# Linear recurrence, expert attention and two MLP mixers in one Trainium2 kernel: query and key products moved earlier in their steps, keys doubled by fewer copies, first loads and the first block's steps reordered

## The chip, the cores and the metric

The kernel runs on one core of one Trainium2 chip. Its time is the device time of one execution in microseconds (us). Of the kernel before three executions were timed; the median counts.

## The reference, cut to what matters

```python
B, H, S, D = 4, 8, 768, 40
state = zeros(B, H, D, D)
for t in range(S):                                  # the recurrence
    y[t]  = r[t] @ state
    Sa    = state @ a[t]
    state = state * w[t] - outer(Sa, b[t]) + outer(v[t], k[t])
x = y as (B, S, 320)
logits = x @ w_gate; the two largest of 4 experts get softmax weights
for e in range(4):                                  # attention of expert e, head size 64
    q, k, v = x @ wq[e], x @ wk[e], x @ wv[e]
    scores = q @ k.T / 8, causal;  a = softmax(scores)
    out += weight_of_e * (a @ v @ wo[e])
u = out + (relu(out.T @ w_tok1) @ w_tok2).T         # token mixer, 768 -> 256 -> 768
return u + relu(u @ w_ch1) @ w_ch2                  # channel mixer, 320 -> 1536 -> 320
```

All tensors are float32. wq and wk are about 33 times as large as the other weights, so the scores are wanted exact: query and key are each held as a rounded high part and a low part (the rest).

## The kernel before

The program has two parts, one after the other, `recurrence` and `mixers`. In both, every engine has its own written-out program, and the engines are tied together by semaphores; the order of the work on each engine is the order of these loops.

**recurrence.** The sequence is cut into 6 blocks of 128 time steps, and each block into 11 units of 3 heads (the last has 2): 66 units. A unit is split into 4 chunks of 32 steps. A loop over ticks k runs a pipeline over the units: tick k does the products of unit k, the solve of unit k-1, the chain of states of unit k-2 and the outputs of unit k-3. Ahead of tick 0 stand 20 ticks (-20 to -1) that only prepare block 0: DVE scans the decays of a unit (`prep_prefix`, `prep_suffix`, `prep_scale`, called for the units that `prep_units(k)` names), POOL scales its keys (`scale_keys`), ACT makes three masked copies (`amaskn`, L669), TensorE makes a small product from them (`small`, L421), ACT copies it out (`nstage`, L643), and SP writes it to memory (`tri_scratch`, L294). In one tick ACT first drains the product of this tick's unit and then masks the next unit's. When the 11 small products of block 0 are in memory, SP loads them as matrices (`load_matrices`), and in tick 0 DVE inverts them in 62 small operations (INV_STEPS, L753 and L758) with the tile `invs`, which starts from unit matrices (`load_unit_matrices`, read from the 128 by 128 identity in pieces of 128 bytes). SP stores the inverses and loads them back (`store_inverses`, `load_tinv`), and only then can tick 1 solve. For blocks 1 to 5 POOL inverts during the ticks of the block before. `prep_units` gives units 11 to 15 in tick -10, all at once; their decays are the fourth load of `decay` (three slots) and their keys the fourth load of `pack1`.

SP has one queue of loads. It starts with the decays and keys of units 0 to 11, the masks `hm` after the first two, then the constants; the rest is issued in the ticks. The first masks, values and token rows of block 0 (`load_rmask`, `load_values`, `load_vtok`) come after the matrices.

**mixers.** There are 5 passes p over 33 steps j. Pass p does the attention of batch p and, beside it, the channel mixer of batch p-1; pass 0 has no channel mixer and pass 4 no attention. In a step TensorE does, in this order: the scores of a score block (`scores`, n = j-4; 24 of them: two pairs of experts, 6 row blocks u of 128 queries, two experts; block n has u+1 columns of 128 keys), then 0 to 2 turns of the channel mixer (`channels_in`, 16 matrix products of 256 columns; `channels_out`, 12 of 320 columns), then the transposes of the input x (`turn_x`), the products for query or key (`qk`), for value (`values`), the attention product of a finished pair (`attend`), its transpose back (`turn_back`) and the transposes of the probabilities (`turn_probs`). `mlp_turns` spreads the channel mixer's turns over the steps by a count of the attention's work in each (`attention_load`). `qk_fills` says in which step which of the 8 query and key products stands: (q or k, pair of experts, half of the sequence).

All these products, but for scores and `channels_out`, go through a ring of four PSUM banks (`bank`, `begin`); a bank is free when ACT and DVE have both drained it. ACT drains the high part and DVE the low part, that is the product minus the high part (`qk`: L1307 on ACT, L1427 on DVE). A query is kept as one tile of 128 partitions for each expert: high part in rows 0 to 63, low part in rows 64 to 127. Keys are kept twice: `kh` has the high part in both halves, `kl` the low part in both halves. So a query product needs 2 copies on ACT and 2 subtractions on DVE, a key product 4 and 4, each of 64x384. `scores` multiplies the query tile with `kh` (L1144) and adds its product with `kl` (L1145), and then the causal mask (L1147). DVE takes the row maximum (L1462, L1463), ACT the exponential (L1320), and the next score block may be written only then, as passes 1 to 4 have a single score bank.

A wait is written as `pe.wait_ge(semaphore, count)`. `freed(s)` waits until ACT and DVE have drained product s, whether or not an earlier wait of TensorE already asked for as much.

Of the kernel before, what the change touches and what calls it, by code (L numbers as in the profile page):

```python
# [82 lines left out]
def recurrence(nc, sems, em1, em2, rz, wz, vn, consts, x_dram, tri_dram, inv_dram, wqkvg, shared):  # L83

    cmask_d, bd_d, hm_d, id_d, ones_d = consts
# [27 lines left out]
    with ExitStack() as ctx:  # L113
# [92 lines left out]
        def _(sp):  # L206
# [31 lines left out]
            def load_tinv(u, i):  # L238
                units = range(i * PER, min(i * PER + PER, UB))
                if u:  # L240
                    sp.wait_ge(full, pos["TA", (u - 1) * UB + units[-1]] + 1)
                else:
                    sp.wait_ge(zeroed, 1)
# [5 lines left out]

            load_decay(0)  # L250
            load_keys(0)
            sp.dma_start(hm[:, :], hm_d).then_inc(hm_in, 16)
# [13 lines left out]
            def load_unit_matrices():  # L266
                sp.dma_start(invs[:, :, :], id_d[0:C, 0:C].partition_broadcast(P)).then_inc(mats_in, 16)
# [6 lines left out]

            for k in ticks:
                y = k - 3
                if k == -LEAD + 8:
                    load_unit_matrices()
                if k == INV0:
                    store_inverses(0)  # L280
                if live(k + 2):
                    load_rmask(k + 2)
                q, i = divmod(k + LEAD + 5, PER)
                if i == 0 and PW <= q < NG:
                    load_decay(q)
                q, i = divmod(k + LEAD + 4, PER)
                if i == 0 and 3 <= q < NG:
# [3 lines left out]
                for f in small_units(k):  # L291
# [8 lines left out]
                    if f == UB - 1:  # L300
# [6 lines left out]
                        load_values(0)  # L307
                        load_vtok(0)
                        load_values(1)
                        load_values(2)  # L310
# [31 lines left out]
        def _(pool):  # L342
            pool.wait_ge(hm_in, 16)

# [18 lines left out]
            for k in range(FIRST + 2, NUNIT):  # L363
# [3 lines left out]
                if live(a):  # L367
                    u, g = unit(a)
                    if a >= PF:
                        pool.wait_ge(full, pos["L", a - PF] + 1)  # L370
                    spread(amask[0:RW[g], a % PF, 0:HEADS[g], :], pack1[0:RW[g], a // PER % P1, a % PER, AVEC, :], g).then_inc(am_ready, 1)
# [18 lines left out]
        def _(pe):  # L390
            mm, tr = nc.tensor.matmul, nc.tensor.transpose

            def bank(step):

                i = pos[step]
                if i >= RING:
                    prev = fills[i - RING]
                    if prev in a_pos:
                        pe.wait_ge(free_a, a_pos[prev] + 1)
                    else:  # L400
                        pe.wait_ge(free_v, v_pos[prev] + 1)
                return rot[i % RING]

            def from_v(step):
                pe.wait_ge(free_v, v_pos[step] + 1)

            def from_a(step):
                pe.wait_ge(free_a, a_pos[step] + 1)
# [4 lines left out]
            def small(f):  # L413
# [4 lines left out]
                pe.wait_ge(amn_ready, f + 1)  # L418
# [6 lines left out]
            def turn(a):  # L425
# [3 lines left out]
                pe.wait_ge(scaled, a + 1)  # L429
# [5 lines left out]
            def scores(a, which):  # L435
# [4 lines left out]
                if which == "L":  # L440
                    pe.wait_ge(am_ready, a + 1)
                    l, r = pack1[0:R, a // PER % P1, a % PER, KEY, :], amask[0:R, a % PF, 0:nh, :]
                else:
                    pe.wait_ge(rmask_in[a % PR], (a // PR + 1) * 16)
                    pe.wait_ge(pack2_in[a % P2], (a // P2 + 1) * 16)
# [6 lines left out]
            def values(m_):  # L452
# [5 lines left out]
                if m_ % (UB) == 0:  # L458
                    pe.wait_ge(vtok_in[u % 2], (u // 2 + 1) * 16)
# [4 lines left out]
            def solve(m_):  # L464
# [3 lines left out]
                if g % PER == 0:  # L468
                    pe.wait_ge(tinv_in[g // PER], (u + 1) * CPB * 16)
# [11 lines left out]
            def moves(m_):  # L481
# [3 lines left out]
                pe.wait_ge(chain_free, chain_base(m_))  # L485
# [14 lines left out]
            def advance(s, c):  # L500
# [4 lines left out]
                pe.wait_ge(chain_free, chain_base(s) + 1 + c)  # L505
# [3 lines left out]
            def turn_states(s, last):  # L509
# [6 lines left out]
                pe.wait_ge(chain_free, chain_base(s) + CPB - 1 + last)  # L516
# [52 lines left out]
            for k in ticks:  # L569
                a, m_, s, y = k, k - 1, k - 2, k - 3  # L570
                if k == 0:
                    pe.wait_ge(consts_in, 3 * 16)
                if k == 2:
                    pe.wait_ge(zeroed, 2)
# [35 lines left out]
        def _(act):  # L610
# [9 lines left out]

            for k in range(-LEAD - 1, NUNIT + 3):
# [40 lines left out]
                for f in small_units(k + 1):  # L662
                    u, g = unit(f)
                    R, nh = RW[g], HEADS[g]
                    act.wait_ge(scaled, f + 1)
                    if f >= PF:
                        act.wait_ge(full, pos["N", f - PF] + 1)
                    for j in range(nh):
# [955 lines left out]
```

## Time and profile before

| | us |
|---|---|
| executions of the kernel before | 1306.89, 1299.27, 1299.51 |
| median | 1299.51 |
| the profiled execution, its own time | 1309.0 |
| its span, first to last instruction | 1307.2 |

A profile shows one execution. Busy time is the time in which an engine worked; TensorE has two rows, PE for the products and PEld for loading the weights of a product, which overlaps them. DVE is VectorE, ACT ScalarE, POOL GpSimd, SP the engine that issues the loads and stores. PEclk is the share of TensorE's full clock (2.4 GHz) that was granted; 0.50 is the lower level, 1.2 GHz. An instruction's idle time stands in square brackets with what ended it. Lines are those of the kernel before.

### The profile page before, as it was taken

How to read it: one execution, taken by the hardware profiler on the slowest of the kernel's cores; microseconds unless marked ns; L12 is line 12 of the kernel's file. 1: busy time of each engine (PE TensorE's matmuls, PEld its weight loads, DVE VectorE, ACT ScalarE, POOL GpSimd, SP SyncE). 2: the span in 40 equal slices, each digit the busy share in tenths (PEclk: the TensorE clock that was granted, in tenths of full speed). 3: DMA queues.
4: the chain of work that ended last, by engine and by line, in shares of the span. 5: the costliest groups of instructions: out<-in, count | busy, mean ns of one | idle time of the engine just before them, and what ended most of it. 6: DMA issues, size and time to landing. Idle time of an engine off the chain costs nothing.

```text
span 1307.2 us, 30682 instructions
## 1 busy us (share of the span) xinstructions
PE 1157.9 (89%) x11950; PEld 1003.6 (77%) x11950; DVE 656.2 (50%) x1788; ACT 482.1 (37%) x1403; POOL 328.6 (25%) x552
## 2 busy tenths in 40 slices
PE   2179999999999999997768988999889998899998
PEld 0157888888888888877556877888878887789898
DVE  7675666666665455443663344533445424444211
ACT  4343444444444233324442333433344333433211
POOL 4247748449485471000620000000000000000000
PEclk9968999999999999996789989999899998999999
DMA  7563373463633413132211000010000010000000
GB/s 152 139 140 92 82 165 100 112 155 96 148 109 80 111 46 87 49 87 75 65 70 37 1 1 11 11 44 4 1 11 11 2 47 1 11 1 11 11 11 21
DMA packets 124928, 78.72 MB, mean 60 GB/s; under 512 B 92684, under 2 KB 117252, under 8 KB 124788
## 3 DMA queue, kind: packets, MB, share of 16 engines
q1 hardware_dynamic: 124788, 76.76, 23.0%
q8 instruction: 99, 1.62, 0.5%
q14 instruction: 41, 0.34, 0.1%
HBM read 62.58 MB, written 14.16 MB: 59 GB/s over the span
## 4 chain that ended last, share of the span: by engine, by line
PE 42%; DVE 6%; ACT 5%; issue 2%; DMA 0%; SPq 0%; ACTq 0%; DVEq 0%
PE bank L1025 21%; PE ybank L1025 10%; PE bank L1170 3%; ACT qks L1307 2%; DVE qks L1427 2%; PE bank L1155 2%; PE sbank L1144 2%; PE sbank L1145 1%; DVE mx L1462 1%; PE ybank L1246 1%; ACT probs L1320 1%; DVE h L1481 1%; ACT h L1327 1%; DVE on L1475 1%; PE bank L1183 0%
## 5 line engine op out<-in xcount | busy, mean ns | idle before, releaser
L1025 PE MATMUL bank<-us,wc 128*128 128x256 f32 x1152 | 163.1, 297 | 1.3 <-DVE h L1481 1.3
L1025 PEld LDWEIGHTS bank<-us,wc 128*128 128x128 f32 x1152 | 153.8, 203 | 3.6 <-DVE h L1481 2.0
L1025 PE MATMUL ybank<-wc,h 128*128 128x320 f32 x864 | 149.3, 321 | 0.0
L1481 DVE SCALAR_TENSOR_TENSOR h<-bank,h 128x512 fp32r<-128x512 f32 x72 | 49.8, 691 | 189.4 <-ACT h L1327 189.4
L1025 PEld LDWEIGHTS ybank<-wc,h 128*128 128x128 f32 x864 | 132.9, 195 | 0.2
L1320 ACT ACTIVATE probs<-sbank,nm 128x128 f32<-128x128 f32 (+5 forms) x84 | 53.3, 634 | 163.2 <-DVE nm L1463 163.2
L729 DVE SCALAR_TENSOR_TENSOR stt<-cbank,total,bd 120x120 f32<-120x120 f32 (+1 forms) x198 | 67.1, 339 | 60.6 <-PE cbank L506 50.5
L1427 DVE TENSOR_TENSOR qks<-bank,qks 64x384 fp32r<-64x384 f32 x96 | 53.3, 555 | 73.4 <-ACT qks L1307 72.6
L384 POOL TENSOR_TENSOR invs<-invs,outer 128x31 f32<-128x31 f32 (+15 forms) x155 | 86.4, 557 | 12.1
L1327 ACT ACTIVATE h<-bank 128x512 fp32r<-128x512 f32 x72 | 43.0, 597 | 119.0 <-PE bank L1025 116.7
L379 POOL TENSOR_TENSOR outer<-mats,invs 128x31 f32<-128x31 f32 (+15 forms) x155 | 81.2, 524 | 21.9 <-DMA invs<-in_ident 12.5
L506 PE MATMUL cbank<-stt,phi 120*120 120x120 f32 (+1 forms) x374 | 80.0, 296 | 1.6 <-DVE stt L729 1.2
L347 POOL TENSOR_TENSOR amask<-pack,hm 120x384 f32<-120x384 f32 (+1 forms) x66 | 53.5, 813 | 109.3 <-PE rot L449 109.1
L1144 PE MATMUL sbank<-qks 128*128 128x512 f32 (+2 forms) x112 | 45.9, 410 | 37.4 <-DVE qks L1427 27.0
L790 DVE TENSOR_TENSOR ystage<-rot,scalet 128x120 f32<-128x120 f32 (+1 forms) x66 | 18.4, 279 | 112.8 <-PE rot L565 112.8
L358 POOL TENSOR_TENSOR pack<-pack,suffix 120x256 f32<-120x256 f32 (+1 forms) x66 | 46.9, 711 | 110.3 <-DVE scale L718 61.3
L627 ACT ACTIVATE alv<-rot 128x120 f32<-128x120 f32 (+1 forms) x66 | 17.6, 266 | 148.6 <-PE rot L432 148.6
L506 PEld LDWEIGHTS cbank<-stt,phi 120*120 120x120 f32 (+1 forms) x374 | 53.5, 183 | 13.1 <-DVE stt L729 6.7
L561 PE MATMUL rot<-kbc,rvmat 128*128 128x120 f32 (+1 forms) x384 | 62.3, 300 | 0.0
L669 ACT ACTIVATE amaskn<-pack,hm 120x128 f32<-120x128 f32 x192 | 61.9, 390 | 0.6 <-POOL pack L360 0.5
L657 ACT ACTIVATE snt<-rot 120x480 f32<-120x480 f32 (+1 forms) x66 | 36.8, 558 | 62.2 <-PE rot L518 62.2
L1155 PE MATMUL bank<-ident,probs 128*128 128x128 f32 x336 | 58.2, 292 | 1.6 <-DVE qks L1427 1.6
(152 smaller groups left out, 2633.0 us busy)
## 6 DMA issues: line engine op xcount, KB each, us to landing
pack<-in_em SPq DMA_DIRECT2D x17, 720.0 KB, 6.5
rmask<-in_rz SPq DMA_DIRECT2D x60, 180.0 KB, 2.6
pack<-in_em SPq DMA_DIRECT2D x60, 120.0 KB, 2.3
decay<-in_wz SPq DMA_DIRECT2D x17, 255.0 KB, 3.4
vtok<-in_vn SPq DMA_DIRECT2D x6, 640.0 KB, 5.0
probs<-x_scratch SPq DMA_DIRECT2D x4, 960.0 KB, 5.3
out<-yst SPq DMA_DIRECT2D x24, 160.0 KB, 1.9
x_scratch<-ystage SPq DMA_DIRECT2D x60, 60.0 KB, 1.6
```

The costliest lines, as they stand in the source:

```text
L379: nc.gpsimd.tensor_tensor(prod, mats[:, 0:t, t:t + 1].to_broadcast([P, t, w]), invs[:, t:t + 1, t:C].to_broadcast([P, t, w]), ALU.mult).th ...
L384: nc.gpsimd.tensor_tensor(tgt, tgt, prod, ALU.subtract).then_inc(inv_step, 1)
L506: mm(cbank[0:R, c, P:P + R], phi[0:R, s % 2, c, 0:R], state(s, c), start=False, stop=True, skip_group_check=True).then_inc(chain_full, 1)
L561: mm(o[:, j * R:(j + 1) * R], rvmat[:, y % RING, j, :], kbc[:, y % RING, 0, 0:R], start=False, stop=False, skip_group_check=True)
L669: last = cp(amaskn[0:R, f % PF, j, :], pack1[0:R, f // PER % P1, f % PER, AVEC, :], ACT.Copy, scale=hm[0:R, j:j + 1])
L729: v.scalar_tensor_tensor(state(s, c + 1), cbank[0:R, c, P:P + R], total[0:R, to, g, (c + 1) % CPB:(c + 1) % CPB + 1], bd[0:R, 0:R], ALU.mu ...
L1025: m = nc.tensor.matmul(o, l, rr, start=first and n == 0, stop=last and n == len(pairs) - 1)
L1144: mm(o[:, k0:k1], q, kh[:, e % 2, k0:k1], start=True, stop=False)
L1155: m = tr(o[:, (j - j0) * P:(j - j0 + 1) * P], prob[:, n % 2, j * P:(j + 1) * P], ident[:, :])
L1320: cp(prob[:, n % 2, 0:w], score_bank(a, n)[:, 0:w], ACT.Exp, bias=nm[:, n % 2, :], scale=SCORE_SCALE, accum_out=sums[:, n % 8:n % 8 + 1]). ...
L1427: m = v.tensor_tensor(lo[to * HD:(to + 1) * HD, el, hs], o[el * HD:(el + 1) * HD, 0:HALF], f(hi[fr * HD:(fr + 1) * HD, el, hs]), ALU.subtract)
L1481: v.scalar_tensor_tensor(h2[:, i % 3, 1, :, :], o, 0.0, f(h2[:, i % 3, 0, :, :]), ALU.max, ALU.subtract)\
```

## The change

First the recurrence. Ahead of the ticks SP now issues the unit matrices, masks, values and token rows of block 0, the fourth load of keys and of decays; `hm` comes second of all. The unit matrices are read from a 32 by 32 identity of their own, in pieces of 4 KB. Units 11 to 15 are prepared in tick -3 instead of -10. In the ticks before -1 ACT masks the next unit before it drains this one. ACT zeroes `carry` at its very start, in place of tick -8. POOL waits for `hm` only where it uses it.

```diff
-    late = {-LEAD + 10: (11, 16), 0: (16, 19), 1: (19, 22), 2: (22, 25), 3: (25, 28)}
+    late = {-3: (11, 16), 0: (16, 19), 1: (19, 22), 2: (22, 25), 3: (25, 28)}
...
-                sp.dma_start(invs[:, :, :], id_d[0:C, 0:C].partition_broadcast(P)).then_inc(mats_in, 16)
+                sp.dma_start(invs[:, :, :], eye_d.partition_broadcast(P)).then_inc(mats_in, 16)
...
+            load_unit_matrices()
+            load_rmask(0)
+            load_values(0)
+            load_vtok(0)
+            load_keys(3)
+            load_rmask(1)
+            load_values(1)
+            load_values(2)
+            load_decay(3)
             for k in ticks:
...
+            zero(carry[:, :, :].rearrange("p x e -> p (x e)"))
             for k in range(-LEAD - 1, NUNIT + 3):
...
+                if k < -1:
+                    for f in small_units(k + 1):
+                        mask_small(f)
                 for f in small_units(k):
```

TensorE no longer repeats a wait: a wait is written only if no earlier one asked for as high a count of that semaphore.

```diff
+            def until(signal, count):
+
+                if reached.get(signal.name, 0) < count:
+                    reached[signal.name] = count
+                    pe.wait_ge(signal, count)
```

In the mixers, the query and key products move to other steps and, in the step, to just behind the scores, on TensorE, ACT and DVE alike:

```diff
-        at = {2: ("q", 0, 0), 3: ("k", 0, 0), ATT - 1: ("q", 0, 1), ATT + 1: ("k", 0, 1),
+        at = {1: ("q", 0, 0), 2: ("k", 0, 0), 3: ("k", 0, 1), ATT - 1: ("q", 0, 1),
               ATT + 6: ("q", 1, 0), ATT + 10: ("k", 1, 0), ATT + 12: ("q", 1, 1), ATT + 14: ("k", 1, 1)}
...
                     if a < B and 0 <= n + 1 < NU:
                         scores(a, n + 1)
+                    if a < B:
+                        for x, pair, h in qk_fills(j):
+                            qk(a, x, pair, h)
                     if m >= 0:
                         for x in mlp_turns(j):
```

`kl` keeps the low key in rows 0 to 63 only; rows 64 to 127, opposite the low part of the query, are zeroed once by ACT, in pass 0. So the product of the low query with the low key is left out of the scores, and L1145 still takes 128 rows. ACT copies the high key once, into the half in which the product stands, and from batch 1 on POOL copies it to the other half, behind its weight splits; in batch 0 ACT still does. DVE starts behind each copy, not behind both, and TensorE's scores wait for POOL (`doubled`).

```diff
             def qk(a, x, pair, h):
+
                 o = drain(("qk", a, x, pair, h))
                 dst = (qs if x == "q" else kh)[:, :, h * HALF:(h + 1) * HALF]
                 for el in range(2):
-                    for top in range(1 if x == "q" else 2):
-                        m = cp(dst[top * HD:(top + 1) * HD, el, :], o[el * HD:(el + 1) * HD, 0:HALF], ACT.Copy)
-                m.then_inc(free_a, 1)
+                    to = own_half(x, el)
+                    m = cp(dst[to * HD:(to + 1) * HD, el, :], o[el * HD:(el + 1) * HD, 0:HALF], ACT.Copy)
+                    if x == "k" and a == 0:
+                        m = cp(dst[(1 - to) * HD:(2 - to) * HD, el, :], o[el * HD:(el + 1) * HD, 0:HALF], ACT.Copy)
+                    m.then_inc(qk_hi, 1)
+                act.wait_ge(qk_hi, 2 * qk_pos["qk", a, x, pair, h] + 2)
+                act.sem_inc(free_a, 1)
...
+                        cp(kl[HD:P, :, :], ident[HD:P, 0:1].unsqueeze(2).to_broadcast([P - HD, 2, S]), ACT.Copy, scale=0.0).then_inc(cast, 1)
                         cp(negb[:, :], on[:, 4, 0:P], ACT.Copy).then_inc(cast, 1)
...
+            for s in dup_pos:
+                _, a, x, pair, h = s
+                hs = slice(h * HALF, (h + 1) * HALF)
+                for el in range(2):
+                    pool.wait_ge(qk_hi, 2 * qk_pos[s] + el + 1)
+                    m = nc.gpsimd.tensor_copy(kh[(1 - el) * HD:(2 - el) * HD, el, hs], f(kh[el * HD:(el + 1) * HD, el, hs]))
+                m.then_inc(doubled, 1)
...
-                for el in range(2):
-                    for to in ((1,) if x == "q" else (0, 1)):
-                        fr = 0 if x == "q" else to
-                        m = v.tensor_tensor(lo[to * HD:(to + 1) * HD, el, hs], o[el * HD:(el + 1) * HD, 0:HALF],
-                                            f(hi[fr * HD:(fr + 1) * HD, el, hs]), ALU.subtract)
+                for el in range(2):
+                    fr = own_half(x, el)
+                    dve.wait_ge(qk_hi, 2 * qk_pos["qk", a, x, pair, h] + el + 1)
+                    m = v.tensor_tensor(lo[to * HD:(to + 1) * HD, el, hs], o[el * HD:(el + 1) * HD, 0:HALF],
+                                        f(hi[fr * HD:(fr + 1) * HD, el, hs]), ALU.subtract)
```

The names in the orders that follow: `bank<-us,wc` is `channels_in`, `ybank<-wc,h` is `channels_out` (with `eyes,us` its first part), `bank<-ident,probs` of L1104 (now L1144) is the transpose of x, `bank<-xts,wqkv` of 128x384 a query or key product, `bank<-wqkv,xts` a value product, `sbank<-qks` the scores.

TensorE at the start of pass 1, steps 0 to 4, before:

```order
L1025 MATMUL bank<-us,wc 128x256 x16
L1104 MATMUL bank<-ident,probs 128x128 x9
L1025 MATMUL bank<-us,wc 128x256 x16
L1104 MATMUL bank<-ident,probs 128x128 x9
L1025 MATMUL ybank<-wc,h 128x320 x6
L1246 MATMUL ybank<-eyes,us 128x256 x5
L1025 MATMUL ybank<-wc,h 128x320 x6
L1246 MATMUL ybank<-eyes,us 128x256 x5
L1025 MATMUL bank<-xts,wqkv 128x384 x16
L1025 MATMUL bank<-wqkv,xts 128x260 x16
L1144 MATMUL sbank<-qks 128x256
```

and the same place after the change:

```order
L1051 MATMUL bank<-us,wc 128x256 x16
L1144 MATMUL bank<-ident,probs 128x128 x9
L1051 MATMUL bank<-xts,wqkv 128x384 x8
L1144 MATMUL bank<-ident,probs 128x128 x9
L1051 MATMUL bank<-xts,wqkv 128x384 x8
L1051 MATMUL bank<-us,wc 128x256 x16
L1051 MATMUL bank<-xts,wqkv 128x384 x8
L1051 MATMUL ybank<-wc,h 128x320 x6
L1288 MATMUL ybank<-eyes,us 128x256 x5
L1051 MATMUL bank<-wqkv,xts 128x260 x16
L1186 MATMUL sbank<-qks 128x256
```

The first query product now stands right behind the transposes of x that it needs, and three of these products, not two, stand ahead of the first scores; value products alone stand between the last of them and the scores. Around score block 12 (step 15 and 16), whose key product is the sixth of the eight, TensorE's order is the same in both kernels.

SP's queue from its start, before:

```order
L217 DMA pack<-in_em 120x1536
L257 DMA cmask<-in_cmask 128x128
L258 DMA bd<-in_bd 120x120
L259 DMA ident<-in_ident 128x128
L294 DMA tri_scratch<-nstage 128x3x32 x7
L212 DMA decay<-in_wz 120x544
L294 DMA tri_scratch<-nstage 128x3x32
L263 DMA mats<-tri_scratch 48x1024
L267 DMA invs<-in_ident 128x32x32
```

and after:

```order
L259 DMA ident<-in_ident 128x128
L267 DMA invs<-in_eye 128x1024
L229 DMA rmask<-in_rz 120x384
L223 DMA pack<-in_em 120x256
L235 DMA vtok<-in_vn 128x1280
L217 DMA pack<-in_em 120x1536
L229 DMA rmask<-in_rz 120x384
L223 DMA pack<-in_em 120x256 x2
L212 DMA decay<-in_wz 120x544
L301 DMA tri_scratch<-nstage 128x3x32 x8
L263 DMA mats<-tri_scratch 48x1024
```

Nine loads now stand ahead of the first write of a small product.

## Rows read from the trace of the kernel before

**Rows 1.** Busy time by stage: start:end, length, then PE, PEld, DVE, ACT, POOL, PEclk, DMA share, GB/s.
```profile
0.00:42.20 42.20, 8.03 (x121) 4.27 (x124) 24.01 (x81) 21.96 (x59) 22.12 (x39) 1.00 0.76 165
...
125.00:566.00 441.00, 438.89 (x6445) 362.84 (x6447) 266.79 (x759) 173.38 (x620) 238.40 (x416) 1.00 0.41 103
...
597.00:707.40 110.40, 80.44 (x529) 66.93 (x528) 62.73 (x165) 50.85 (x131) 33.62 (x40) 0.84 0.23 72
707.40:878.50 171.10, 156.39 (x1124) 142.47 (x1125) 72.83 (x186) 62.84 (x152) 0.00 (x0) 0.96 0.02 7
```

**Rows 2.** Timeline of pass 1, around score blocks 0, 4 and 12.
```profile
723.36 1.15 PE L1104 MATMUL bank<-ident,probs 128*128 128x128 f32 x9
...
725.84 0.56 DVE L1418 TENSOR_TENSOR xts<-bank,xts 64x384 fp32r<-64x384 f32 x1
...
738.39 0.36 PE L1144 MATMUL sbank<-qks 128*128 128x256 f32 x1 [2.64 <-DVE qks L1427]
...
760.21 0.66 PE L1144 MATMUL sbank<-qks 128*128 128x384 f32 x1 [3.25 <-ACTq L1323]
...
798.13 1.97 ACT L1307 ACTIVATE qks<-bank 64x384 fp32r<-64x384 f32 x4
...
802.65 0.36 PE L1144 MATMUL sbank<-qks 128*128 128x256 f32 x1 [4.04 <-DVE qks L1427]
...
825.40 0.33 PE L1177 MATMUL bank<-ident,oraw 128*128 128x128 f32 x1 [1.27 <-DVE qks L1427]
```

**Rows 3.** Busy time of stretches behind these waits, columns as in rows 1.
```profile
739.00:742.40 3.40, 3.40 (x17) 3.40 (x17) 0.42 (x2) 0.51 (x3) 0.00 (x0) 0.50 0.02 5
...
759.40:766.20 6.80, 5.99 (x25) 5.71 (x26) 2.58 (x9) 2.22 (x7) 0.00 (x0) 0.50 0.01 2
...
803.80:807.20 3.40, 3.40 (x17) 3.40 (x16) 0.00 (x0) 0.41 (x2) 0.00 (x0) 0.50 0.00 0
```

**Rows 4.** Groups by form of the mixers: drains of query and key.
```profile
L1427 DVE TENSOR_TENSOR qks<-bank,qks 64x384 fp32r<-64x384 f32 x96 | 53.3, 555 | 73.4 <-ACT qks L1307 72.6
L1307 ACT ACTIVATE qks<-bank 64x384 fp32r<-64x384 f32 x96 | 46.6, 485 | 25.0 <-PE bank L1025 22.8
```

**Rows 5.** Groups by form of pass 0: DVE's same drain, and copies on POOL.
```profile
L1427 DVE TENSOR_TENSOR qks<-bank,qks 64x384 fp32r<-64x384 f32 x24 | 13.3, 556 | 19.5 <-ACT qks L1307 19.3
...
L1075 POOL CAST wc<-wt 128x512 fp32r<-128x512 f32 x15 | 9.2, 610 | 25.2 <-DVEq L1455 25.2
```

**Rows 6.** Timeline of pass 0, three waits of TensorE.
```profile
628.65 0.45 PE L1177 MATMUL bank<-ident,oraw 128*128 128x128 f32 x1 [3.30 <-ACT oraw L1371]
...
657.39 0.55 PE L1144 MATMUL sbank<-qks 128*128 128x256 f32 x1 [4.35 <-DVE qks L1427]
...
671.45 0.69 PE L1155 MATMUL bank<-ident,probs 128*128 128x128 f32 x2 [1.60 <-DVE qks L1427]
```

**Rows 7.** A stretch of pass 0, columns as in rows 1.
```profile
626.30:636.60 10.30, 7.37 (x30) 5.41 (x31) 8.74 (x29) 4.22 (x13) 5.90 (x7) 0.50 0.01 2
```

**Rows 8.** Timeline of the first 42 us, around the start of the inversion.
```profile
27.18 0.44 DVE L697 TENSOR_TENSOR_SCAN prefix<-decay,ones_at 120x136 f32<-120x136 f32 x1 [3.84 <-DMA decay<-in_wz]
...
30.40 0.22 ACT L643 ACTIVATE nstage<-rot 128x64 f32<-128x64 f32 x1 [0.64 <-PE rot L421]
...
34.03 1.59 ACT L619 ACTIVATE carry<-hm 128x1680 f32<-128x1680 f32 x1
...
35.90 0.68 POOL L358 TENSOR_TENSOR pack<-pack,suffix 120x256 f32<-120x256 f32 x1 [11.20 <-DMA pack<-in_em]
...
41.75 0.56 DVE L689 TENSOR_TENSOR lmat<-rot,cmask 128x384 f32<-128x384 f32 x1 [10.17 <-PE rot L449]
```

**Rows 9.** First loads, columns as in rows 1.
```profile
0.00:17.20 17.20, 1.74 (x28) 0.71 (x32) 13.02 (x41) 5.63 (x16) 9.28 (x19) 1.00 0.85 195
```

**Rows 10.** DVE groups by form, 9 to 27 us (POOL busy).
```profile
L705 DVE TENSOR_TENSOR_SCAN suffix<-decay,ones_at 120x136 f32<-120x136 f32 x7 | 5.1, 724 | 0.0
```

**Rows 11.** DVE groups by form, 27 to 42 us (POOL waiting until 35.90).
```profile
L705 DVE TENSOR_TENSOR_SCAN suffix<-decay,ones_at 120x136 f32<-120x136 f32 x4 | 1.7, 414 | 0.0
```

More of the change, by code:

```diff
@@ L619, in zero, with mask_small @@
                 cp(t, hm[:, 0:1].to_broadcast(list(t.shape)), ACT.Copy, scale=0.0).then_inc(zeroed, 1)
+            def mask_small(f):
+                u, g = unit(f)
+                R, nh = RW[g], HEADS[g]
+                act.wait_ge(scaled, f + 1)
+                if f >= PF:
+                    act.wait_ge(full, pos["N", f - PF] + 1)
+                for j in range(nh):
+                    last = cp(amaskn[0:R, f % PF, j, :], pack1[0:R, f // PER % P1, f % PER, AVEC, :], ACT.Copy, scale=hm[0:R, j:j + 1])
+                last.then_inc(amn_ready, 1)
+            zero(carry[:, :, :].rearrange("p x e -> p (x e)"))
             for k in range(-LEAD - 1, NUNIT + 3):
@@ L661, in _ @@
                     cp(nwut[0:R, m_ % 2, :], got(("WT", m_))[0:R, 0:P], ACT.Copy).then_inc(free_a, 1)
[L662 to L668, printed above, removed]
-                        last = cp(amaskn[0:R, f % PF, j, :], pack1[0:R, f // PER % P1, f % PER, AVEC, :], ACT.Copy, scale=hm[0:R, j:j + 1])
-                    last.then_inc(amn_ready, 1)
+                if k >= -1:
+                    for f in small_units(k + 1):
+                        mask_small(f)
                 if k == -LEAD + 12:
                     zero(tinv[:, :, :].rearrange("p x t -> p (x t)"))
-                    zero(carry[:, :, :].rearrange("p x e -> p (x e)"))
         @block.vector
@@ L897, in mixers @@
                 fills.append(("s", a, n + 1))
+            if a < B:
+                fills += [("qk", a, x, pair, h) for x, pair, h in qk_fills(j)]
             if m >= 0:
@@ L1138, in scores @@
                         freed(("qk", a, x, pair, u // (NBLK // 2)))
+                    if a > 0:
+                        until(doubled, dup_pos["qk", a, "k", pair, u // (NBLK // 2)] + 1)
                 q = qs[:, e % 2, u * P:(u + 1) * P]
@@ L1266, in _ @@
                             turn_x(a, h, i)
-                        for x, pair, h in qk_fills(j):
-                            qk(a, x, pair, h)
                         for w in v_fills(j):
@@ L1349, in _ @@
                         exps(a, n + 1)
+                    if a < B:
+                        for x, pair, h in qk_fills(j):
+                            qk(a, x, pair, h)
                     if m >= 0:
@@ L1500, in _ @@
                         maxes(a, n + 1)
+                    if a < B:
+                        for x, pair, h in qk_fills(j):
+                            qk(a, x, pair, h)
                     if m >= 0:
@@ L1512, in _ @@
                             turn_x(a, h, i)
-                        for x, pair, h in qk_fills(j):
-                            qk(a, x, pair, h)
                         if n in (1, 2, 3):
```

98 lines of the change are left out of this document (51 added, 47 removed).

## Prediction

> **What bounds the kernel now.** I read the page first (span, busy shares, the clock in slices), then the busy time by stage, then in each stage the timeline of TensorE with the waits in brackets, and last what released them. Of the stages [rows 1] the reader is to see three kinds. In the recurrence from 125 to 566 us TensorE is busy 438.9 of 441.0 us at full clock: nothing beside it counts, and whatever the change takes away there can give back at most 2.1 us. Before it lie 42.2 us of preparation in which TensorE works 8 us, and an inversion by DVE. In the mixers, passes 1 to 3 have one pattern (pass 1 stands for them: 171.1 us, TensorE busy 156.4, clock 0.96), and pass 0 is loose (110.4 us, busy 80.4, clock 0.84). Pass 4 has no query and key products and is left as it is.
>
> In pass 1 TensorE's waits are few [rows 2]: 2.64 us before score block 0 and 4.04 before block 12, both for DVE's last subtraction of a key; 3.25 before block 4, where the released instruction waited for the exponential of the block before, itself late since a key's copies and subtractions stood ahead of it on ACT and DVE; and 1.27 at 825.40. Sum 11.2. Behind the first three the granted clock is 0.50 for 3.4, 6.8 and 3.4 us [rows 3], that is 1.2 of 2.4 GHz. While TensorE was at work 12.8 us at that level (3.40 + 5.99 + 3.40), the same work at full clock takes half, so the waits cost up to 6.4 us more. What can be had is 17.6 us a pass, 53 us in three.
>
> **Passes 1 to 3.** A key drain is now 4 copies of 485 ns on ACT, 1.97 in all, and 4 subtractions of 555 ns on DVE, 2.2, one behind the other: 798.13 + 1.97 + 2.2 is 802.3, and the scores start at 802.65 [rows 2, 4]. After the change it is 2 and 2, and DVE starts behind the first copy: 0.49 + 2 x 0.56 = 1.6 us from the product to the last subtraction, not 4.2. POOL, which does nothing in these passes [rows 1], makes the other two copies. The trace has no 64x384 copy on POOL; the nearest is 128x512, 0.61 us [rows 5], so I take 0.6 for each and bound it between 0.5 (as ACT's) and 1.2 (twice it). POOL's second copy then ends at 2 x 0.49 + 0.6 = 1.6 as well: it is as late as DVE, not later.
>
> Score block 12 is the cleanest, as TensorE's order there is the same: ACT starts at 798.13, scores may start at about 798.13 + 1.7 = 799.8 in place of 802.65, so 2.8 of the 4.04 go and 1.2 stay. If the shorter wait no longer brings the half clock, 1.7 more: I take all of it, 4.5, and bound it 2.5 to 4.5; I count 4.3.
>
> Score block 4: its key product moves from step 6 to step 3, so no key drain stands ahead of the row maximum and the exponential. The 3.25 go but for some 0.8 of that chain; with the 3.0 of the clock (5.99 / 2) 5.5, bounds 2 to 6.
>
> Score block 0: its key no longer stands right in front of it. The products of values come between and cover the key's 1.6 us, so the 2.64 goes. But two new waits come. The first query product now stands right behind the transposes of x, of which DVE drains the last from 725.84 to 726.40 [rows 2]; the transposes end at 723.36 + 1.15 = 724.51, so TensorE waits some 1.9 us there, where turns of the channel mixer had covered it. The three products in close steps also fill the ring of four banks: some 0.7. So 2.64 + 1.7 of clock - 2.6 = 1.5, bounds -2 (the new wait also takes the clock) to 4. The wait of 1.27 at 825.40 is DVE's share of a key drain and goes: 1.3.
>
> A pass gains 1.5 + 5.5 + 4.3 + 1.3 = 12.6, say 12.5; three gain 37. Bounds by the terms: 20 to 45. The zeros opposite the low queries change no size of a product: L1145 still takes 128 rows, so nothing on TensorE.
>
> **Pass 0.** Its waits of 3.30, 4.35 and 1.60 us [rows 6] are behind the same drains, or behind products that now stand earlier. ACT makes all four copies here still, but DVE starts behind the first and has 2 subtractions. The 3.30 goes (the key of the second half is drained before the attention begins); of 4.35, 1.7 goes (copies and subtractions overlap, two subtractions are gone); of 1.60, 1.3. At half clock stand 10.3 us with TensorE busy 7.4 [rows 7]: up to 3.7, I take 2. Against it, ACT zeroes 64x1536 of `kl` at the head: 128x1680 took 1.59 us [rows 8], so 1.45. It delays the first drains, but score block 0 then waits for a key that is done early, and I count 0 for it and 1.5 as its bound. Sum 8, bounds 2 to 13.
>
> **The start.** The stage ends when DVE begins to invert, behind `lmat` at 41.75. That waited for POOL's `amask`, which stood behind units 11 to 15, whose keys POOL waited for by 11.2 us until 35.90 [rows 8]. The small products were done at 30.40. After the change the keys are loaded early and POOL's `amask` of unit 0 stands ahead of units 11 to 15; what is left is DVE's preparation of these five units behind the last load, `decay`. It now stands behind all the other first loads. The first loads came in at 195 GB/s [rows 9], the fourth decays landed near 27.2; with the loads moved ahead of it I estimate 29.9. Five units at DVE's pace of 1.1 us end at 35.4, and `lmat` at 36: 6 us gained. But POOL now works beside it. DVE's backward scan took 0.72 us on average beside a busy POOL and 0.41 while POOL waited [rows 10, 11]; a unit has two scans, so up to 0.6 a unit, 3 us in five. I take 5 us gained, bounds 1 to 9. ACT's zeroing and masks leave the path too, as does the order of masks and drains: worth nothing beyond that, as 30.40 is not what ends the stage. The nine loads ahead of the first write of a small product delay the matrices; by the same rate they are in just before the inversion starts, and if they are not, this is the lower bound. All behind the inversion shifts with it.
>
> The Trainium skill speaks against POOL's copies here: by "SBUF — State Buffer", section "SBUF: two separate sides", DVE and GpSimd share a port pair as an exclusive lock, held for a whole instruction. The rows agree for operations within SBUF (the scans above), and for the drains they show no price: the subtraction from PSUM took 556 ns in pass 0, where POOL was busy 33.6 us, and 555 over all passes [rows 1, 4, 5]. If the lock did hold here, each key would be late by one POOL copy, and the sum would be some 2 us a pass less.
>
> **Repeated waits.** By the two programs TensorE loses some 390 separate waits, none of which can hold it back, since an earlier one asked for as much. In the stage with most of them it is idle 2.1 of 441 us [rows 1]. I take 0, bound 2.
>
> **The sum.** 5 + 8 + 37 = 50 us. The profiled execution took 1309.0, 9.5 above the median of the runs, 1299.5; on that median: 1249.5.
>
> **The rivals.** (1) The waits are only traded. At the head of a pass the new wait behind the transposes brings the half clock too (-2), before block 4 the chain of maximum and exponential stays the bound (2), block 12 gives its wait but not its clock (2.5), and the 1.3 at 825.40 turns up elsewhere: some 3 a pass, 9 in three; with 5 and 8 that is 22: 1277.5. For it speaks that the transposes' only cover is taken away; against it, that before blocks 4 and 12 the key drain itself is most of the chain. (2) The waits shrink, but the clock drops behind the shorter ones as before: 6.4 us a pass less, 19 in three: 1268.5. For it: 1.2 us of wait is left before block 12, and the new one is 1.9. Against: a mean clock of 0.96 over 171.1 us is 0.04 x 171.1 / 0.5 = 13.7 us at half clock, and the three stretches are 13.6 [rows 1, 3], so the wait of 1.27 brought none. (3) The other side: POOL's copies are late, and TensorE waits before scores for each of the twelve key products of passes 1 to 3. It decides from 50 / 12 = 4.2 us a product on; at 6 us each the time is 1249.5 + 72 = 1321.5. That would take copies of several times the 0.61 of a row twice as wide [rows 5], or as slow a start behind the semaphore; for it speaks only that POOL has no such work in the trace of before. (4) The change does not do what it says: the drains' order still decides each wait, and the preparation waits for something else at 42 us: 1299.5.
>
> **How the numbers follow.** Forecast 0.60, rival 1 0.18, rival 2 0.14, rival 3 0.04, rival 4 0.04. Its own terms' bounds give 1 + 2 + 20 = 23 to 9 + 13 + 45 = 67 of gain; all at one end is unlikely, so the forecast's own range is 1232 to 1264. The range that holds the time 8 times in 10 takes in rival 2 and comes up to rival 1: 1231 to 1276. About 1% (13 us) is what a measurement of this kernel can tell from no change. Faster by more: all but rivals 3 and 4: 0.92. Within 1%, rival 4 and half of the mild cases of rival 3: 0.05. Slower: 0.03.
>
> **What would show it.** In the profile after: in passes 1 to 3, 158 to 160 us each; the wait before score block 12 near 1.2, before block 4 under 1, none before block 0, a new one of about 2 us for DVE's drain of x before the first query product, and no stretch at 0.50 behind blocks 4 and 12. Pass 0 near 102 us. `lmat` near 37. The stage from ramp to recurrence as long as before. POOL copies of 0.6 us that no score waits for. It is wrong if passes 1 to 3 stay above 165 us, if scores wait for POOL, or if the inversion starts after 41.

## The result and the profile after

| | before | after |
|---|---|---|
| median of the runs, us | 1303.05 (4 runs, 1299.27 to 1306.89) | 1246.96 (4 runs, 1246.38 to 1250.83) |
| ratio | | 0.9576 (95%: 0.9533 to 0.9619) |
| span of the profiled execution | 1307.2 | 1249.0 |
| mean clock granted | 0.950 | 0.978 |

The change takes 4.2% away, 56 us by the medians and 58.2 by the two spans. The busy time by stage of the changed kernel, cut where the inversion starts, where it ends, and at the first transposes of x of each pass (start:end, length, then PE, PEld, DVE, ACT, POOL, PEclk, DMA share, GB/s):

```profile
0.00:35.82 35.82, 10.33 (x136) 4.99 (x137) 25.83 (x81) 23.51 (x66) 22.25 (x38) 1.00 0.88 211
35.82:60.23 24.41, 2.01 (x16) 1.45 (x14) 22.31 (x62) 1.52 (x7) 1.71 (x3) 1.00 0.33 80
60.23:587.65 527.42, 510.23 (x7304) 420.80 (x7305) 315.89 (x898) 201.04 (x719) 271.64 (x472) 0.98 0.39 103
587.65:704.13 116.48, 91.04 (x606) 75.21 (x607) 61.47 (x163) 55.70 (x138) 33.73 (x40) 0.90 0.23 68
704.13:861.49 157.36, 150.18 (x1126) 136.83 (x1125) 68.52 (x178) 58.97 (x144) 4.02 (x8) 1.00 0.05 15
861.49:1019.51 158.02, 151.59 (x1126) 138.26 (x1125) 68.52 (x178) 59.01 (x144) 4.03 (x8) 0.99 0.05 15
1019.51:1249.00 229.49, 219.58 (x1644) 205.93 (x1642) 80.99 (x196) 71.84 (x165) 4.02 (x8) 0.99 0.03 10
```

and the kernel before, cut at the same places (in [rows 1] pass 0 ends 16 us earlier, so its length there is another):

```profile
0.00:42.22 42.22, 8.05 (x124) 4.29 (x124) 24.03 (x81) 21.98 (x59) 22.14 (x39) 1.00 0.76 166
42.22:66.20 23.98, 3.66 (x37) 2.50 (x28) 21.89 (x63) 3.30 (x13) 1.06 (x2) 0.86 0.40 105
66.20:596.35 530.15, 512.38 (x7304) 422.02 (x7305) 313.34 (x899) 201.00 (x719) 271.79 (x472) 0.96 0.42 102
596.35:723.36 127.01, 97.05 (x606) 80.35 (x607) 66.08 (x171) 54.44 (x137) 33.62 (x40) 0.86 0.20 63
723.36:894.47 171.11, 156.39 (x1127) 142.48 (x1126) 72.84 (x186) 62.84 (x152) 0.00 (x0) 0.96 0.04 14
894.47:1065.30 170.83, 156.38 (x1127) 142.22 (x1126) 72.77 (x186) 62.84 (x152) 0.00 (x0) 0.96 0.04 14
1065.30:1307.20 241.90, 224.00 (x1644) 209.78 (x1642) 85.27 (x204) 75.71 (x173) 0.00 (x0) 0.97 0.03 9
```

The reader is to see: the start 6.4 us shorter, the inversion 0.4 longer, the ramp (the first ticks behind the inversion) and the recurrence 2.7 shorter with a clock of 0.98 in place of 0.96, pass 0 10.5, and passes 1 to 3 (the last row holds pass 4 too) 13.75, 12.8 and 12.4 shorter. These add up to the 58.2. PE's busy time fell by 6.2 us in pass 1 although it does the same products: that is the clock.

All waits of TensorE in pass 1 of over 0.25 us but two (of 0.29 and 0.34), to be held against [rows 2]:

```profile
707.43 1.64 PE L1051 MATMUL bank<-xts,wqkv 128*128 128x384 f32 x8 [2.15 <-DVE xts L1468]
710.80 1.67 PE L1051 MATMUL bank<-xts,wqkv 128*128 128x384 f32 x8 [0.75 <-DVE qks L1477]
736.23 0.41 PE L1186 MATMUL sbank<-qks 128*128 128x384 f32 x1 [0.58 <-ACTq L1371]
...
772.99 0.36 PE L1186 MATMUL sbank<-qks 128*128 128x256 f32 x1 [1.36 <-ACT probs L1425]
```

Block 0 waits no more, block 4 waits 0.58, block 12 1.36; the two new waits are at the head. POOL's copies by form, and a key drain before block 12 on its three engines:

```profile
L1111 POOL CAST qks<-qks 64x384 fp32r<-64x384 f32 x24 | 12.1, 503 | 444.8 <-ACT qks L1351 444.3
```

```profile
770.03 0.90 ACT L1368 ACTIVATE probs<-sbank,nm 128x768 f32<-128x768 f32 x1 [2.43 <-DVE nm L1513]
...
771.14 0.99 ACT L1351 ACTIVATE qks<-bank 64x384 fp32r<-64x384 f32 x2
771.65 1.12 DVE L1477 TENSOR_TENSOR qks<-bank,qks 64x384 fp32r<-64x384 f32 x2 [1.66 <-ACT qks L1351]
771.68 1.05 POOL L1111 CAST qks<-qks 64x384 fp32r<-64x384 f32 x2 [54.28 <-ACT qks L1351]
```

DVE ends at 772.77 and POOL at 772.73, side by side. ACT begins at 771.14 only, since the exponential of block 11 stands ahead of the drain. The row of TensorE's wait of 1.36 names `probs`, but by the program these scores wait for the key's drains on ACT, DVE and POOL and for no drain of `probs`. So where a wait has several ends, look in the program for what it really waits for, and then for the last of these by time: here DVE.

The start, against [rows 8]:

```profile
28.04 0.44 DVE L714 TENSOR_TENSOR_SCAN prefix<-decay,ones_at 120x136 f32<-120x136 f32 x1 [3.70 <-DMA decay<-in_wz]
...
29.35 0.69 POOL L359 TENSOR_TENSOR pack<-pack,suffix 120x256 f32<-120x256 f32 x1 [3.27 <-DVE scale L735]
29.48 0.86 DVE L722 TENSOR_TENSOR_SCAN suffix<-decay,ones_at 120x136 f32<-120x136 f32 x1
...
33.93 0.55 DVE L706 TENSOR_TENSOR lmat<-rot,cmask 128x384 f32<-128x384 f32 x1
35.82 0.21 DVE L770 TENSOR_TENSOR outer<-mats,invs 128x31 f32<-128x31 f32 x1 [1.35 <-DMA mats<-tri_scratch]
```

### The profile page after: what moved, and what is told of

It reads as the page before. It is cut to its first block, busy times and chain, and to the rows that moved or that the text cites. A ratio compares the mean times of both kernels' runs of the same rounds, so it can differ in the third digit from the quotient of the medians.

```text
span 1249.0 us, 29701 instructions
## 1 busy us (share of the span) xinstructions
PE 1135.0 (91%) x11950; PEld 983.5 (79%) x11950; DVE 643.5 (52%) x1756; ACT 471.6 (38%) x1380; POOL 341.4 (27%) x576
## 4 chain that ended last, share of the span: by engine, by line
PE 43%; DVE 5%; ACT 4%; issue 1%; DMA 0%; SPq 0%; ACTq 0%; DVEq 0%
PE bank L1051 23%; PE ybank L1051 10%; PE bank L1212 3%; PE bank L1197 2%; DVE mx L1512 2%; PE sbank L1186 1%; ACT probs L1368 1%; PE sbank L1187 1%; PE ybank L1288 1%; DVE h L1531 1%; ACT h L1375 1%; DVE on L1525 1%; PE bank L1225 1%; ACT qks L1351 0%; PE bank L1144 0%
## 5 line engine op out<-in xcount | busy, mean ns | idle before, releaser
L1051 PE MATMUL bank<-us,wc 128*128 128x256 f32 x1152 | 151.4, 284 | 0.0
L1051 PE MATMUL ybank<-wc,h 128*128 128x320 f32 x864 | 144.5, 314 | 0.0
L1051 PEld LDWEIGHTS bank<-us,wc 128*128 128x128 f32 x1152 | 142.7, 189 | 1.6 <-issue 0.5
L1111 POOL CAST qks<-qks 64x384 fp32r<-64x384 f32 x24 | 12.1, 503 | 444.8 <-ACT qks L1351 444.3
L1051 PEld LDWEIGHTS ybank<-wc,h 128*128 128x128 f32 x864 | 129.0, 189 | 0.2
L1051 PE MATMUL bank<-xts,wqkv 128*128 128x384 f32 x256 | 57.3, 370 | 15.4 <-DVE xts L1468 12.5
L431 PE MATMUL rot<-amaskn,pack 120*32 120x96 f32 (+1 forms) x528 | 25.4, 282 | 48.5 <-DVE rvmat L706 23.2
L1051 PEld LDWEIGHTS bank<-xts,wqkv 128*128 128x128 f32 x256 | 47.7, 206 | 18.4 <-DVE xts L1468 14.0
L1512 DVE TENSOR_REDUCE mx<-sbank 128x1 f32<-128x128 f32 (+5 forms) x84 | 52.0, 619 | 18.9 <-PE sbank L1189 18.2
```

Of the source, the lines that this page charges most:

```text
L1051: m = nc.tensor.matmul(o, l, rr, start=first and n == 0, stop=last and n == len(pairs) - 1)
L1512: then(v.reduce_max(mx[:, n % 2, :], score_bank(a, n)[:, 0:w], AX.X))
```

## The experiments

Each ratio is to the kernel before on the same chip. The changed kernel was measured twice: 0.9576, and in the fourth step below 0.9571 (0.9547 to 0.9595; 1247.56 us). Differences in us are between medians. The code cuts show lines changed against the changed kernel.

**1. Part by part.** `start_only` is the kernel before with the changed recurrence; `order_old` the changed kernel with the old steps and the old place of the query and key products; `copies_old` the changed kernel with four copies and four subtractions a key, no POOL and no zeros.

```diff
 # order_old
-        at = {1: ("q", 0, 0), 2: ("k", 0, 0), 3: ("k", 0, 1), ATT - 1: ("q", 0, 1),
+        at = {2: ("q", 0, 0), 3: ("k", 0, 0), ATT - 1: ("q", 0, 1), ATT + 1: ("k", 0, 1),
...
 # copies_old, on DVE
-                    fr = own_half(x, el)
-                    dve.wait_ge(qk_hi, 2 * qk_pos["qk", a, x, pair, h] + el + 1)
...
+                    for to in ((1,) if x == "q" else (0, 1)):
+                        fr = 0 if x == "q" else to
```

> The kernel before with the changed recurrence alone (earlier loads, units 11 to 15 late, masks ahead, TensorE's waits of the recurrence not repeated). My theory: the inversion starts 6.4 us earlier and all shifts with it, so 6.4 us less, up to 9 if the clock at the ramp and at the start of pass 0 also comes out higher as in the changed kernel; ratio 0.993 to 0.995. Rival (the shift is given back at the start of the mixers): under 3 us, ratio 0.998 or more.

Measured 1295.15, ratio 0.9929 (0.9907 to 0.9951), 10.5 us less by the medians and 9.3 by the ratio: at the upper end of my theory's 6.4 to 9.

> The changed kernel, but each key drained by four copies on ACT and four subtractions on DVE behind all of them, nothing on POOL, no zeros. My theory: the wait before score block 12 is back near 4.0 us with 1.7 for the clock, the wait of DVE's drain near 825 of before with 1.3 is back, blocks 0 and 4 stay covered by the new order: 6 us a pass, 3 in pass 0, so 20 in all: 1267, ratio 0.973. Rival (order carries it): under 8 us more, ratio under 0.964.

Measured 1274.44, 0.9778 (0.9753 to 0.9803), 27 us above the changed kernel where I expected 20. Its waits in pass 1:

```profile
709.37 2.90 PE L1051 MATMUL bank<-xts,wqkv 128*128 128x384 f32 x8 [2.15 <-DVE xts L1454]
714.50 1.67 PE L1051 MATMUL bank<-xts,wqkv 128*128 128x384 f32 x8 [0.94 <-DVE qks L1463]
739.94 0.41 PE L1177 MATMUL sbank<-qks 128*128 128x384 f32 x1 [0.58 <-ACTq L1358]
...
779.38 0.55 PE L1177 MATMUL sbank<-qks 128*128 128x256 f32 x1 [4.07 <-DVE qks L1463]
...
802.60 0.33 PE L1210 MATMUL bank<-ident,oraw 128*128 128x128 f32 x1 [0.97 <-DVE qks L1463]
```

The waits are where they were expected: the new order alone takes them away before blocks 0 and 4, not before 12. The clock behind the 4.07 of pass 1 cost more than I had put: it is at 0.51 for 6.8 us, not 3.4, and this pass is 8.1 us longer than the changed kernel's; passes 2 and 3 are 6.0 and 5.3 longer, about as forecast. The two profiled executions differ by 21.3 us (1270.3 and 1249.0), so some 6 of the 27 between the medians stay unexplained.

> The changed kernel with its fewer copies and its start, but the query and key products back in their old steps and at their old place behind the transposes of x. My theory (the fewer copies carry most of it, the new order only part): before score block 0 and block 4 TensorE waits some 0.3 and 1.2 us with one stretch of half clock, but the two waits at the head of a pass (2.15 and 0.75) are gone; 0 to 3 us a pass longer than changed, pass 0 some 3 longer; 1250 to 1258, ratio to before 0.960 to 0.966. Rival (the order is what took the waits away): about 5 us a pass longer, 1262 or more, ratio 0.969 or more.

Measured 1244.36, 0.9547 (0.9522 to 0.9573), and when it was measured again:

> The run order_old once more (fewer copies, old steps), with more rounds, beside the next: ratio 0.955 as before; if the new order is worth anything beside the fewer copies, 0.957 or more.

1242.88, 0.9527 (0.9496 to 0.9557). Both theories fell: the kernel without the new order is not slower, and by the medians some 3 to 5 us faster. The intervals overlap those of the changed kernel (0.9533 to 0.9619 and 0.9547 to 0.9595), so the whole times alone don't settle it. The stages say more: each kernel has two profiled executions, which agree within 0.2 us in each of passes 1 to 3. Here the passes are 155.3, 155.3 and 226.8 us, against 157.4, 158.0 and 229.5: 7.5 us less in three. In pass 0 the new order is worth something: the pass takes 117.4 and 117.7 us with the old order, and 116.5 and 113.9 with the new one.

```profile
702.60:857.90 155.30, 150.07 (x1126) 136.71 (x1125) 68.55 (x178) 58.97 (x144) 4.02 (x8) 1.00 0.05 15
857.90:1013.20 155.30, 150.12 (x1126) 136.78 (x1126) 68.55 (x178) 58.98 (x144) 4.03 (x8) 1.00 0.05 15
1013.20:1240.00 226.80, 218.08 (x1645) 204.47 (x1643) 81.00 (x196) 71.84 (x165) 4.03 (x8) 1.00 0.03 10
```

Why, its timeline at the first score block shows:

```profile
712.92 2.09 PE L1050 MATMUL bank<-wqkv,xts 128*128 128x260 f32 x16
714.98 0.36 PE L1185 MATMUL sbank<-qks 128*128 128x256 f32 x1
...
732.67 0.41 PE L1185 MATMUL sbank<-qks 128*128 128x384 f32 x1 [1.02 <-ACTq L1369]
```

```profile
713.64 1.12 DVE L1474 TENSOR_TENSOR qks<-bank,qks 64x384 fp32r<-64x384 f32 x2 [0.28 <-ACT qks L1349]
```

The key's drain now ends at 714.76, inside the two value products that stood behind the key all along (to 714.98). With four copies it stuck out of them by 2.64 us; with two it doesn't, and there is nothing left for the new order to cover. Before block 4 the new order saves 1.02 - 0.58 = 0.44 us; at the head it costs 2.15 + 0.75. By parts, as ratios to before: the start 0.9929; start and order 0.9778; start and fewer copies 0.9547 and 0.9527; all three 0.9576 and 0.9571. The order is worth 1.5% on its own. Beside the fewer copies it costs 7.5 us in passes 1 to 3 and gives 1 to 4 back in pass 0: in all nothing, or a small loss.

**2. The waits not repeated.** `if reached.get(signal.name, 0) < count:` became `if True:`.

> The changed kernel with every repeated wait of TensorE written again. My theory: a wait that is already met costs nothing that the time shows; ratio as of the changed kernel, 0.9576 within 0.0015 (2 us). Rival (each separate wait of some 390 costs TensorE tens of ns): 8 us or more longer, ratio 0.964 or more.

Measured 1249.23, 0.9585 (0.956 to 0.9611): no difference from 0.9576 and 0.9571 that can be told. The rival's 0.964 lies outside the interval, a cost of up to some 5 us in all does not. The profile narrows it. These are 400 us of the recurrence, the changed kernel first and `waits_all` below it:

```profile
160.00:560.00 400.00, 399.47 (x5862) 330.48 (x5861) 242.71 (x683) 155.74 (x558) 207.87 (x362) 1.00 0.40 106
160.00:560.00 400.00, 399.32 (x5869) 329.87 (x5871) 242.83 (x680) 156.47 (x558) 207.87 (x361) 1.00 0.40 105
```

TensorE is as busy with the repeated waits as without, within 0.15 us, and passes 1 to 4 take 445.0 us in place of 444.9.

**3. The drain's parts.** `act_doubles`: ACT makes the second copy in every batch, POOL none. `split_late`: DVE waits for both copies. `pool_slow`: POOL makes each copy four times.

```diff
 # act_doubles
-                    if x == "k" and a == 0:
+                    if x == "k":
...
 # split_late
-                    dve.wait_ge(qk_hi, 2 * qk_pos["qk", a, x, pair, h] + el + 1)
+                    dve.wait_ge(qk_hi, 2 * qk_pos["qk", a, x, pair, h] + 2)
...
 # pool_slow
+                    for again in range(3):
+                        nc.gpsimd.tensor_copy(kh[(1 - el) * HD:(2 - el) * HD, el, hs], f(kh[el * HD:(el + 1) * HD, el, hs])).then_inc(redone, 1)
```

> The changed kernel with ACT making the second copy of a key in every batch, POOL nothing. My theory: the second subtraction of DVE starts one copy (0.49 us) later, which shows only before score block 12, where nothing covers the key: 0.5 us a pass, up to 2.2 where the clock falls behind it; 1 to 7 us more in all, ratio 0.959 to 0.963. Rival (POOL's copy is what the scores wait for): same or faster.

Measured 1253.74, 0.9637 (0.9619 to 0.9654), 6 to 7 us more; the ratio lies just above my range. Before block 12 TensorE waits 2.37 us, 1.0 more and not 0.5. I had counted one copy too few: DVE is released only behind each pair of ACT's copies, so its second subtraction starts behind the fourth copy, 2.02 us after ACT's first began, and not behind the second.

> The changed kernel, but DVE starts its two subtractions only behind ACT's second copy. My theory: DVE's last subtraction ends 0.5 us later in every query and key drain, seen at two places a pass (the second wait at the head, and before score block 12): 1 us a pass, 3 to 5 in all with pass 0, ratio 0.960 to 0.962. Rival: no difference, as ACT's exponential, not the drain, holds block 12.

Measured 1260.17, 0.9683 (0.9665 to 0.9701): some 13 us more, not 3 to 5. The waits moved as expected, 0.51 at the head and 0.53 before block 12:

```profile
713.29 1.67 PE L1051 MATMUL bank<-xts,wqkv 128*128 128x384 f32 x8 [1.26 <-DVE qks L1477]
...
775.99 0.36 PE L1186 MATMUL sbank<-qks 128*128 128x256 f32 x1 [1.89 <-DVE qks L1477]
```

but behind the 1.89 stands a stretch near half clock that the changed kernel doesn't have behind its 1.36:

```profile
777.60:781.00 3.40, 3.40 (x17) 3.40 (x17) 0.00 (x0) 0.00 (x0) 0.00 (x0) 0.53 0.00 0
```

It costs 1.6 us. The pass went from 157.4 to 159.9 us: 1.04 of waits and this. Passes 1 to 3 of this profile are together 7.3 us longer, pass 0 is 2.7 longer; the last few us of the difference between the medians I can't place.

> The changed kernel with each copy of POOL made four times over, one waiting for the other: a pair takes about 4.9 us in place of 1.05. My theory: only the key before score block 12 has no cover, so 3.6 us a pass and 1.7 of clock with it: 11 to 17 us in all, ratio 0.966 to 0.971. Rival 3 of the prediction (each of the twelve keys is waited for): 12 x 3.8, 46 us, ratio 0.993.

Measured 1266.46, 0.9727 (0.9708 to 0.9747), 19 us more, a little above my range and far from the rival's 46. One of four keys a pass is waited for:

```profile
775.29 0.55 PE L1191 MATMUL sbank<-qks 128*128 128x256 f32 x1 [4.66 <-POOL qks L1116]
```

It is 3.3 us longer than 1.36; the keys of blocks 0, 6 and 18 stay covered even so. Passes 1 to 3 are 5.4, 5.2 and 6.0 us longer; what the wait doesn't account for is the clock, which is at 0.65 and 0.59 for the 7 us behind this wait in passes 1 and 2.

**4. What is left.** Two waits are left, at the head and before block 12. `head` moves the channel mixer's second turn in between the transposes and the first query product; `head_swap` is that, and ACT drains the key ahead of the exponential of block 11; `order_swap` is `order_old` with the same swap.

```diff
 # head
-            return min(TURNS, max(0, round((total * j / NSTEP - sum(attention_load(i) for i in range(j))) / 17)))
+            return (j == 2) + min(TURNS, max(0, round((total * j / NSTEP - sum(attention_load(i) for i in range(j))) / 17)))
...
 # head_swap and order_swap, on ACT
+                    if a < B and j == ATT + 10:
+                        for x, pair, h in qk_fills(j):
+                            qk(a, x, pair, h)
                     if a < B and 0 <= n + 1 < NU:
                         exps(a, n + 1)
```

> The changed kernel once more, beside the two that follow: ratio 0.957, with waits of 2.15 and 0.75 at the head of each pass.

Measured 1247.56, 0.9571. The wait of 2.15 is at the head of each pass, that of 0.75 in pass 1 only.

> The changed kernel with the channel mixer's second turn moved between the first transposes of x and the first query product, which stands behind it in that step. My theory: the 2.15 us wait for DVE's drain of x is covered by a turn of 2.15, and the half clock that came behind it in passes 2 and 3 goes: 2.1 a pass and up to 3.4 of clock, 6 to 10 us less than changed, ratio 0.950 to 0.953. Rival (the wait is traded against another ring bank): within 2 us of changed.

Measured 1242.98, 0.9537 (0.9511 to 0.9563), 4.6 us less than the changed kernel beside it (1247.56), short of the 6 to 10. The 2.15 is gone (0.43 stays there), the 0.76 for the ring stays. Pass 1 is 156.1 us, 1.2 less; passes 2 and 3 are 2.0 and 2.2 less, as the half clock at their heads is gone too, but that had cost under 1 us each (see the last section), not up to 1.7.

> As the run before, and ACT drains the key of score block 12 ahead of the exponential of block 11, not behind it. My theory: the wait of 1.36 before block 12 falls to some 0.3: 1 us a pass, 3 to 4 less than the run before, ratio 0.947 to 0.951. Rival (the exponential, now late, holds the single score bank as long): no gain.

Measured 1237.05, 0.9488 (0.9461 to 0.9514), 5.9 us less again, more than the 3 to 4 expected. Before block 12:

```profile
764.56 0.36 PE L1193 MATMUL sbank<-qks 128*128 128x256 f32 x1 [0.24 <-ACTq L1381]
```

> As the run before, and ACT drains the key of score block 12 ahead of the exponential of block 11. My theory: the wait of 1.43 before block 12 falls to some 0.3, as in head_swap: 1.1 us a pass and 2 in pass 0, so 4 to 6 us less than the run before, ratio 0.950 to 0.952, level with head_swap within 3 us. Rival: no gain.

Measured 1236.52, 0.9477 (0.9448 to 0.9505), 6.4 less than `order_old` beside it, a little more than the 4 to 6 expected. It and `head_swap` can't be told apart, and both beat the changed kernel by some 10 us; `order_swap` does it without the new order of products.

## Why the prediction was right in its number, and where its steps were not

I forecast 1249.5 us (1231 to 1276), a gain of 50 read from the profiled execution and taken off the median of 1299.51. Measured were 1246.96, and 58.2 between the spans. The gain was 56 to 58, so the sum was short by 6 to 8. That the time came out within 2.5 us is in part luck, as the median of the kernel before now stands 3.5 us higher.

- **Passes 1 to 3**, forecast 37: 13.75 + 12.8 + 12.4 = 39.0. Of the 13.75 in pass 1 the clock is 6.2, where my terms had 6.4. Block 12, 4.04 to 1.2: it is 1.36, and the run `copies_old` with its 4.07 shows that the fewer copies are the cause. The head, a new wait of 1.9 and one of 0.7: they are 2.15 and 0.75. Block 4 "under 1": 0.58. The bounds that I gave for the three passes, 20 to 45, don't follow from my own terms: their lower ends make some 3 a pass (rival 1 says so) and their upper ends some 16, so 9 to 47.
- **The cause of blocks 0 and 4 was misplaced.** The step that failed is the one that gave 5.5 us of a pass to the move of block 4's key, and the cover of block 0 to the value products that "come between". Each is true against four copies. Against two it isn't: `order_old` waits nothing before block 0, 1.02 before block 4 and has no half clock in these passes. So of block 4's 5.5 us the fewer copies alone bring 2.2 of wait and all of the clock, and the move 0.4. I had added the parts of the change as if each had the whole wait to itself; the two parts remove the same wait, and the one that costs a new wait at the head is the one that could go.
- **Pass 0**, forecast 8: 10.5, inside its bounds. The 3.30 fell to 0.34 and the wait for the first key of the second pair from 4.35 to 2.38, which I had put at 2.65. In a second profile of the changed kernel the pass took 2.5 us less (113.9), so the term is known no better than to 3 us. I had overlooked a loss: at the head of this pass too the first query product now stands right behind the transposes. TensorE waits 5.99 us there, where it had waited 2.70 and then 2.63 before the first scores, and these scores come 18.1 us behind the first transpose instead of 15.6. With the zeros but in the old order (`order_old`) they come after 16.2 and 14.9, so it is the order and not the zeros.
- **The start**, forecast 5: 6.4. Two errors met. The last decays landed at 28.04 and not at 29.9, and they hold four units, not five. Beside POOL these units start 1.6 us apart on DVE (29.13, 30.73, 32.33), in place of 1.1: the direction that [rows 10] against [rows 11] gave. So `lmat` stands at 33.93, 3 us before the forecast 37. But the matrices, which I held to be in time, are not: DVE waits for them until 35.82. The bound of this stage is now the way of the small products through memory.
- **Not in the sum**: 2.7 us in the ramp and the recurrence, less 0.4 in the inversion. The clock is 0.98 there, and 0.96 before. `start_only` has it too, and more. But this term scatters: in the thirteen profiles with the changed recurrence it ends between 583.95 and 589.25 us, and before at 596.35. Why it scatters so stays open.
- **Repeated waits**, forecast 0: no cost that the whole time or the stages show. **Rival 3**, POOL late: POOL's copy takes 0.503, at the low end of my bounds, and `pool_slow` shows that three keys in four are still covered when it takes four times as long. **Rival 2**, the clock falls behind the shorter waits: not behind the 1.36 in any of passes 1 to 3. **Rival 1** has its mechanism in a small way, at the head of passes 2 and 3 (in the last section).

## What to carry to other kernels

Two remedies for one wait don't add: price each with the other in place, and measure the change with either part taken out. Making the drain itself shorter (fewer copies, the second engine started behind the first piece, an idle engine for a copy that nobody waits for) came out better than moving the product away, since a move takes its cover from somewhere else. In an order where one engine serves two chains, look for what it does ahead of the short one: swapping one drain with one exponential gave 6 us for no work at all, in both orders. Passes 1 to 3 show 1.1 each; the other 3 stand in pass 0 of both profiles, where one execution differs from the next by as much.

## What the runs showed of the hardware

The clock's answer to a wait isn't a matter of the wait's length alone. In the changed kernel the first wait at the head of passes 1, 2 and 3 is the same, 2.15 us, with TensorE at work before it. Behind it the clock is at its lower level (1.2 GHz) for 3.4 us in passes 2 and 3, and at its upper (2.4 GHz) in pass 1:

```profile
866.30:869.70 3.40, 3.40 (x15) 3.19 (x14) 2.63 (x5) 2.27 (x5) 0.00 (x0) 0.50 0.00 0
1023.30:1026.70 3.40, 3.40 (x15) 3.31 (x14) 0.83 (x2) 1.22 (x3) 0.00 (x0) 0.50 0.00 0
709.00:713.00 4.00, 3.25 (x24) 3.01 (x23) 2.70 (x5) 2.71 (x6) 0.00 (x0) 1.00 0.00 0
```

So such a wait has a second price that is paid or not. It can be less than the work lost (1.7 us in 3.4): at half clock TensorE no longer has to wait the 0.75 us for the next product, and pass 2 took 158.02 us against the 157.36 of pass 1. Its rows at the head:

```profile
864.79 1.66 PE L1051 MATMUL bank<-xts,wqkv 128*128 128x384 f32 x8 [2.15 <-DVE xts L1468]
866.28 2.08 PE L1144 MATMUL bank<-ident,probs 128*128 128x128 f32 x9
```

Before block 12 the wait of 1.36 brought no such stretch in any of the three passes, and the 1.89 of `split_late` brought one in each (0.53, 0.56 and 0.63 over 3.4 us). But the still longer 2.37 of `act_doubles` brought one in pass 2 (0.53) and none in pass 1. With `order_old`, whose longest wait in pass 1 is 1.43, no pass from 1 to 3 has such a stretch.

DVE's scan took 0.86 us beside POOL at 29.48, as it took 0.72 on average beside POOL and 0.41 alone before [rows 10, 11], while DVE's subtraction from PSUM stayed at 555 ns with POOL's copy running beside it. That a DVE operation with two SBUF inputs and a GpSimd operation that reads SBUF hold each other up is the lock that the Trainium skill describes ("SBUF — State Buffer", section "SBUF: two separate sides"); the subtraction, which reads one of its inputs from PSUM, agrees with it too.
